# Contexts of one set of attention units and scores of the next in one run of matmuls

## What was changed

The period of a set goes from six steps to five, and its contexts from the fourth step of the set to the fifth, which is the step of the next set's scores. There TensorE issues the contexts and behind them the scores, with nothing between. To make room, the halves of the two banks change roles from set to set: an odd set has scores and contexts in columns 256 to 511 and transposes in 0 to 255, so that new scores fall on the transposes of the set before, which have been copied out. TensorE waits for copied contexts only ahead of a tile's first set. In exchange ScalarE copies the contexts only once the next scores are finished, and VectorE's peak work on a set begins only once the contexts of the set before are copied.

```diff
--- before.py
+++ after.py
@@ -38,10 +38,10 @@
 G_SLOTS = 4
 P_SLOTS = 2
 QKV_SLOTS = 9
-S_STEPS = {6 * v: v for v in range(QUADS)}
-N_STEPS = {6 * v + 1: v for v in range(QUADS)}
-T_STEPS = {6 * v + 3: v for v in range(QUADS)}
-C_STEPS = {6 * v + 4: v for v in range(QUADS)}
+S_STEPS = {5 * v: v for v in range(QUADS)}
+N_STEPS = {5 * v + 1: v for v in range(QUADS)}
+T_STEPS = {5 * v + 3: v for v in range(QUADS)}
+C_STEPS = {5 * v + 5: v for v in range(QUADS)}
 QUAD_UNITS = [[(0, 0), (0, 1), (1, 0), (1, 1)], [(0, 2), (1, 2), (2, 2), (3, 2)], [(2, 0), (2, 1), (3, 0), (3, 1)]]
 W_FIRST = 3
 W_LAST = [2 * M - 2, 2 * M - 1]
@@ -177,14 +177,19 @@
                 return acc_ps[:, 2 * v:2 * v + 2]
             return att_ps[:]
 
+        def halves(A, v):
+
+            banks = attention_banks(A, v)
+            return (banks[:, :, 0:256], banks[:, :, 256:512])[::1 - 2 * (v % 2)]
+
         def scores_at(A, v):
-            return attention_banks(A, v)[:, :, 0:QUAD * KEYS].rearrange("p h (u k) -> p h u k", u=QUAD)
+            return halves(A, v)[0].rearrange("p h (u k) -> p h u k", u=QUAD)
 
         def turned_at(A, v):
-            return attention_banks(A, v)[:, :, 2 * P:4 * P].rearrange("p b (u q) -> p b u q", u=2)
+            return halves(A, v)[1].rearrange("p b (u q) -> p b u q", u=2)
 
         def context_at(A, v):
-            return attention_banks(A, v)[:, :, 0:2 * P].rearrange("p h (s q) -> p h s q", s=2)
+            return halves(A, v)[0].rearrange("p h (s q) -> p h s q", s=2)
 
         def context_home(v):
 
@@ -253,8 +258,8 @@
             def quad_scores(A, v):
                 loaded, count = quad_load(A, v)
                 pe.wait_ge(loaded, 64 * count)
-                if not first(A):
-                    pe.wait_ge(context_copied, QUADS * A + v)
+                if not first(A) and v == 0:
+                    pe.wait_ge(context_copied, QUADS * A)
                 sc = scores_at(A, v)
                 for i in range(QUAD):
                     q, k, _ = unit_parts(A, QUAD * v + i)
@@ -335,12 +340,12 @@
                 for s in range(STEPS):
                     if s < M and not (T0 == 0 and s < 2):
                         up(T, T0, s)
+                    if attend and s in C_STEPS:
+                        quad_context(T + 1, C_STEPS[s])
                     if attend and s in S_STEPS:
                         quad_scores(T + 1, S_STEPS[s])
                     if attend and s in T_STEPS:
                         quad_transpose(T + 1, T_STEPS[s])
-                    if attend and s in C_STEPS:
-                        quad_context(T + 1, C_STEPS[s])
                     if s >= DOWN_LAG:
                         down(T, T0, s - DOWN_LAG)
 
@@ -408,6 +413,8 @@
 
             def quad_copy(A, v, T=None):
                 act.wait_ge(context_ready, QUADS * A + v + 1)
+                if v + 1 < QUADS and T is not None:
+                    act.wait_ge(scores_ready, QUADS * A + v + 2)
                 if v == 0 and T is not None:
                     act.wait_ge(x_lo_ready, KD * (T + 1))
                 nc.scalar.activation(context_home(v), context_at(A, v), ACT.Copy).then_inc(context_copied, 1)
@@ -463,10 +470,10 @@
                     if s < M:
                         activate(T, T0, s)
                         split_g(T, T0, s)
+                    if attend and s in C_STEPS:
+                        quad_copy(T + 1, C_STEPS[s], T)
                     if attend and s in S_STEPS:
                         quad_exp(T + 1, S_STEPS[s])
-                    if attend and s in C_STEPS:
-                        quad_copy(T + 1, C_STEPS[s], T)
                     n = None if w_first is None or s >= M or s < w_step else w_first + s - w_step
                     if n is not None and (w_first >= M or n < M):
                         split_w(n)
@@ -534,6 +541,8 @@
 
             def quad_peak(A, v):
                 dve.wait_ge(scores_ready, QUADS * A + v + 1)
+                if not first(A) and v > 0:
+                    dve.wait_ge(context_copied, QUADS * A + v)
                 sc = scores_at(A, v)
                 side = (0, G - 1)[A % 2]
                 for i in edges(A, v):
```

## What the kernel has to compute

```python
# attention: B, H, S, D = 4, 8, 768, 64; chunk 32, left 16, right 8, 8 memory keys
for c in range(S // 32):
    keys   = [8 memory keys] + k[c*32 - 16 : c*32 + 40]      # cut at the ends of the sequence
    scores = q_chunk @ keys.T / sqrt(64)
    scores = scores - max(scores)
    a      = exp(scores);  a = a / (sum(a) + 1e-9)
    out[:, :, chunk] = a @ values
x = out as (3072, 512)
# first layer
r = max(x @ w_in, 0);  x = (s * r * r + b) @ w_out
# second layer
h = x @ w2_in;  out = (h - tanh(h)) @ w2_out
```

## The kernel as it stood

| | |
|---|---|
| median of the timed runs | 1163.2 us |
| the profiled execution, its own time | 1163.88 us |
| span of its trace | 1162.1 us |
| TensorE matmuls busy | 1140.5 us, 98% |
| VectorE busy | 472.4 us, 41% |
| ScalarE busy | 370.4 us, 32% |
| the chain that ended last, TensorE's share | 97% |
| granted TensorE clock, mean | 0.998 |

### Profiler output for the unedited kernel

One profiled execution on the slowest core, in us unless ns is written; L12 is line 12 of the kernel. 1 busy time (PEld: TensorE's weight loads), 2 busy tenths in 40 slices (PEclk: granted clock), 3 DMA queues, 4 the chain that ended last, 5 costly groups with the idle time before them and its releaser, 6 DMA issues.

```text
span 1162.1 us, 20490 instructions
## 1 busy us (share of the span) xinstructions
PE 1140.5 (98%) x8928; PEld 1074.1 (92%) x8928; DVE 472.4 (41%) x836; ACT 370.4 (32%) x682; POOL 7.5 (1%) x7
## 2 busy tenths in 40 slices
PE   4999999999999999999999999999999999999998
PEld 3899999999999999999999999899999989999997
DVE  5666444344453444544455232332323233232322
ACT  2444223233232332322445232322323222232322
POOL 0000000000000000000002000000000000000000
PEclk9999999999999999999999999999999999999999
DMA  7452112121121221210433010010101001010000
GB/s 279 142 170 94 46 46 89 63 77 56 47 73 47 62 104 47 73 46 1 164 127 109 1 46 9 1 55 1 55 1 55 1 1 55 1 55 1 28 1 28
DMA packets 24345, 68.50 MB, mean 59 GB/s; under 512 B 2624, under 2 KB 2752, under 8 KB 24256
## 3 DMA queue, kind: packets, MB, share of 16 engines
q1 hardware_dynamic: 19648, 51.39, 12.8%
q10 hardware_dynamic: 4608, 15.80, 4.2%
HBM read 54.59 MB, written 12.58 MB: 58 GB/s over the span
## 4 chain that ended last, share of the span: by engine, by line
PE 97%; DMA 1%; DVE 1%; SPq 1%; ACT 0%; issue 0%
PE h_ps L295 16%; PE h_ps L297 15%; PE h_ps L296 15%; PE acc_ps L318 8%; PE acc_ps L327 8%; PE acc_ps L328 8%; PE acc_ps L320 8%; PE acc_ps L319 8%; PE acc_ps L326 8%; PE att_ps L287 2%; PE att_ps L264 2%; DMA act_tmp<-qkv_in 1%; PE att_ps L271 1%; SPq L206 0%; PE acc_ps L287 0%
## 5 line engine op out<-in xcount | busy, mean ns | idle before, releaser
L295 PE MATMUL h_ps<-x_hi,w_hi 128*128 128x384 f32 x1024 | 345.6, 338 | 2.2 <-DVE w_lo L529 2.2
L297 PE MATMUL h_ps<-x_hi,w_lo 128*128 128x384 f32 x1024 | 344.8, 337 | 0.0
L296 PE MATMUL h_ps<-x_lo,w_hi 128*128 128x384 f32 x1024 | 344.0, 336 | 0.0
L430 ACT ACTIVATE act_tmp<-h_ps 128x384 f32<-128x384 f32 x256 | 125.8, 491 | 520.5 <-PE h_ps L297 520.5
L295 PEld LDWEIGHTS h_ps<-x_hi,w_hi 128*128 128x128 f32 x1024 | 193.2, 189 | 8.2 <-DVE w_lo L529 2.6
L296 PEld LDWEIGHTS h_ps<-x_lo,w_hi 128*128 128x128 f32 x1024 | 193.2, 189 | 4.8
L297 PEld LDWEIGHTS h_ps<-x_hi,w_lo 128*128 128x128 f32 x1024 | 193.0, 188 | 0.0
L584 DVE TENSOR_TENSOR act_tmp<-h_ps,act_tmp 128x384 f32<-128x384 f32 x128 | 71.3, 557 | 273.3 <-ACT act_tmp L430 273.3
L318 PE MATMUL acc_ps<-g_hi,w_hi 128*128 128x384 f32 x512 | 177.0, 346 | 0.0
L320 PE MATMUL acc_ps<-g_hi,w_lo 128*128 128x384 f32 x512 | 171.3, 335 | 0.0
L319 PE MATMUL acc_ps<-g_lo,w_hi 128*128 128x384 f32 x512 | 171.1, 334 | 0.0
(11 more groups left out here) (56 smaller groups left out, 637.7 us busy)
## 6 DMA issues: line engine op xcount, KB each, us to landing
qkv_sb<-qkv_in SPq DMA_DIRECT2D x93, 320.0 KB, 4.1
w_raw<-w_in ACTq DMA_DIRECT2D x28, 512.0 KB, 3.4
x_scratch<-y SPq DMA_DIRECT2D x8, 768.0 KB, 3.4
x_raw<-x_scratch SPq DMA_DIRECT2D x8, 768.0 KB, 5.9
out<-y SPq DMA_DIRECT2D x7, 768.0 KB, 4.2
w_raw<-w_in SPq DMA_DIRECT2D x2, 512.0 KB, 7.3
qkv_sb<-w_in ACTq DMA_DIRECT2D x2, 512.0 KB, 7.0
out<-y SPq DMA_DIRECT2D x3, 256.0 KB, 2.0
```

The lines of the kernel that those rows point to most:

```text
L295: pe.matmul(h, wh, x_hi[:, k], start=(i == 0), stop=False, skip_group_check=True)
L296: pe.matmul(h, wh, x_lo[:, k], start=False, stop=False, skip_group_check=True)
L297: mm = pe.matmul(h, wl, x_hi[:, k], start=False, stop=(i == KD - 1), skip_group_check=True)
L430: nc.scalar.activation(act_tmp[:, m % 2], h_ps[:, m % 2, 0:TILE], ACT.Tanh if second(T0) else ACT.Relu).then_inc(act_done, 1)
```

## Forecast, written ahead of the run

The prediction took TensorE to bound the kernel everywhere, busy 1140.5 of 1162.1 us. 14 joins at about 0.2 us save 2.8 us, of which about 2.4 us remain after the tile switch: 1160.8 us, from 1158.7 to 1163.2.

## Measured

The edit hardly moved the run time (-0.18%).

| | before | after |
|---|---|---|
| median of 14 timed runs each | 1163.49 us | 1161.69 us |
| lowest to highest | 1161.13 to 1164.55 | 1158.74 to 1163.19 |
| the profiled execution, its own time | 1163.88 us | 1161.64 us |
| span of its trace | 1162.1 us | 1159.8 us |

The ratio of after to before is 0.9982, with an interval of 0.9973 to 0.999: 1.8 us faster, which is 0.18%, with 1.2 to 3.1 us inside the interval. The times of either kernel scatter over 3 us and more.

The account below looks back on a forecast made before the run.

Parts of the forecast that it names:

- Only TensorE's own stream counts, unless the new waits reach it: Whole kernel: TensorE is busy 1140.5 of 1162.1 us, so other engines matter only if the new waits reach it.
- A join saves about 0.2 us: TensorE, seven tiles with attention: each context run joined to scores drops two borders, about 0.2 us; 14 save 2.8 us.
- The change from 64x64 to 64x32 tiles keeps some of it, 0.4 us in all: At the joins on TensorE: switching from context to score tiles keeps some of the 2.8 us, leaving about 2.4 us.
- The new waits do not stall later tiles: Later tiles: g_lo comes some 5 us after an up projection's end, TensorE wants it over 8 us on; no stall.
- The first tile has less room: First tile: VectorE also splits weights there, so it has less room for the new waits; no size given.
- The strongest way to slower: At each join: copy, peak and weight splits hold TensorE 0.5 us, 7 us against 2.8 saved, kernel 1167.4 us; slower 0.08.

## Review

### Why the prediction was right, and where it was off

The forecast was about 2.4 us of gain, to 1160.8 us, with a range of 1158.7 to 1163.2 us. Measured were 1161.69 us and a ratio of 0.9982 (0.9973 to 0.999), 1.8 us of gain. The time lies in the range and the direction is right. Of the stated outcomes "faster by over 0.2%" had the chance 0.5 and "within 0.2%" 0.42; the measured 0.18% falls just inside the second, and its interval takes in both.

The main cause is the joins: the places where the contexts of one set run straight into the scores of the next. TensorE is busy 98% of the span, and every change from a run of small matmuls to the wide ones and back costs it 0.1 us each way. Contexts that run straight into the next scores save one change out and one in. A tile of the first layer with two such joins takes 74.35 us instead of 74.76. With the same period, halves and waits, but twelve wide matmuls between contexts and scores, a tile took 74.76 us again and the kernel 1164.43 us; with the period of five alone it took 74.76 us and 1163.77 us; with every context run cut in two, 75.37 us and 1168.58 us.

Point by point:

- **Only TensorE's own stream counts, unless the new waits reach it.** Right: its busy time fell by 1.8 us, the span by 2.3 us. In the first tile the new waits did reach it (below).
- **A join saves about 0.2 us.** Right: 0.41 us for two.
- **The change from 64x64 to 64x32 tiles keeps some of it, 0.4 us in all.** Wrong in size. The contexts took 1.07 us to the scores' start, as long as they took to a wide matmul before, so the join lost nothing of the 0.2 us. Something is fixed inside a run as well: half a context run took 0.60 us where a whole took 1.07, so 0.13 us of every such run does not depend on its length, before wide matmuls and before scores alike. The Trainium skill, page "TensorEngine Tiling (Array Packing)", section "Key Properties", states that changing the tiling mode drains TensorE. The traces agree with a cost at each change of form, 0.1 us on either side of a run and 0.13 us inside it; they do not show what the 0.13 us is made of.
- **The new waits do not stall later tiles.** Right. In the changed kernel the contexts of one join started at 203.61 us, and g_lo (the low part of an activation, which a down projection needs) behind the peak work was finished at 208.78 us (208.17 + 0.61), 5.2 us later, as the estimated 5 us. TensorE came to the down projection that needs it at 213.90 us, 10.3 us later. The prediction had counted three blocks of twelve wide matmuls up to there and over 8 us; there are four, so the margin was wider than it said. The wait costs VectorE 1.46 us of idleness there, and TensorE nothing:

```profile
206.32 0.48 DVE L550 TENSOR_SCALAR att_ps<-att_ps 32x16 f32<-32x16 f32 x4 [1.46 <-ACT x_raw L420]
...
208.17 0.61 DVE L605 SCALAR_TENSOR_TENSOR g_lo<-act_tmp,sb_sb,g_hi 128x384 fp32r<-128x384 f32 x1
```

- **The first tile has less room.** Named, but left out of the sum, and this is the term that was missing. There ScalarE also rounds the weights and issues their loads, and both stood behind the exponential, which waits for VectorE's peaks, which wait for the copied contexts. The exponential began 3.24 us after TensorE had left the scores (56.14 to 59.38) instead of 2.46 us (60.48 to 62.94). The next weight load was issued with it and took 5.2 us to land, and TensorE waited for w_lo, the low part of the weights, a second time, besides the 2.2 us near the tile's start that the kernel before has too. With the weight work put ahead of the exponential, the second wait was gone and the first tile took 68.12 us, in an execution in which TensorE's clock did not fall. The changed kernel's took 70.31 us, of which 1.56 us, an estimate from the distances between the starts behind the 2.2 us wait, come from a low clock, so 68.75 without it. That is 0.6 us. With twelve wide matmuls between contexts and scores the load took 3.3 us, and TensorE still waited for 0.48 us, so the order of work on ScalarE is enough for the loss; how much the slow load adds to it is open. 14 joins x 0.2 us = 2.8 us, less 0.6 us, gives 2.2 us, close to the 2.3 us by which the two traces differ. The forecast of 2.4 us had taken 0.4 us off for the change of tiles, which costs a join nothing, and nothing for the first tile. That its total came out close is luck in part, one wrong deduction standing in for another.
- **The strongest way to slower: the copy, the peak and the weight splits hold TensorE 0.5 us at every join.** It happened in the first tile only, and cost 0.6 us in all instead of 7.

As for why the copy waits for the scores and the peak work for the copy: the halves of one bank are now used by contexts and scores at once. The Trainium skill, page "PSUM — Partial Sum Buffer", section "PSUM bank collisions raise a hardware error", states that two engines must not access one bank in the same partitions at the same time, whatever the address. No run here shows that, and leaving the two waits out wasn't tried.

### What to carry to other kernels

On an engine that never waits, count the changes between kinds of matmul as a cost of their own: read the distance between starts on both sides of a run, multiply by the number of runs, and look for runs that can be put next to each other. When engines are made to wait for each other to get that order, look for the stage in which one of them has other work queued behind the new wait, here weight splits and load issues in the first tile, and put that work ahead of it. Halving a run as an experiment gives the fixed cost inside it, which the distances at its borders don't show.

### What the runs showed of the hardware

The clock behind the opening stall is not the same from execution to execution. TensorE sat idle for 2.2 us in front of an up projection of the first tile (at 38 to 42 us) in all six traces, which is the opening stall. In the windows of the kernel before the granted clock was then 0.50 from 41.60 to 45.01 us, which is the lower of its two levels, 1.2 GHz, and 0.72 in the mean from 41 to 47 us; with the weight split ahead of the exponential it was 1.00. The rows below show the columns: window, length, busy time of TensorE, weight loads, VectorE, ScalarE, GpSimd, granted clock, DMA share, GB/s. Before:

```profile
41.60:45.01 3.41, 3.32 (x10) 3.32 (x11) 2.40 (x4) 1.56 (x2) 0.00 (x0) 0.50 0.46 151
41.00:47.00 6.00, 5.31 (x23) 5.28 (x24) 3.89 (x6) 2.28 (x4) 0.00 (x0) 0.72 0.26 88
```

With the weight split ahead of the exponential:

```profile
41.00:47.00 6.00, 5.47 (x33) 5.44 (x34) 4.60 (x7) 3.62 (x5) 0.00 (x0) 1.00 0.34 101
```

At the low level the wide matmuls start 0.32 us apart, which is 384 columns at 1.2 GHz, and at the high one 0.17 us. Four traces had the low stretch (before, after, contexts one block ahead, contexts cut in two) and two had not (period of five alone, weight split ahead), with the same idle time in front of it. It costs 1.4 to 1.6 us, nearly as much as the whole change brings. It explains a part of the scatter of over 3 us in each kernel's times and not all of it. The three fastest runs of the changed kernel (1158.74 to 1158.91 us) had a mean granted clock of 0.996 or 0.997 and not a higher one, and the other eleven, all at 0.999, spread from 1159.92 to 1163.19 us. Where the clock was low in the fastest ones, and what makes up the rest of the scatter, no trace shows.
